# Two feed-forward layers behind a short convolution: turns moved behind the third down, a fold split around a gate, copies of the input's halves on two engines

## The edit

On TensorE the turn of a segment moves from behind the first down to behind the third, in all segments but two (`LATE_TURNS`), and up 4 then comes straight behind down 0. On VectorE the last addition of the fold moves from ahead of step 1's `gate_lo` to behind the gate of step 2, and the last convolution step moves from step 1 to step 2 or 3. The copies of the input's halves are split: ACT copies the high parts (`spread_hi`) and VectorE the low ones (`spread_lo`), each straight behind the operations that make these parts. The ACT and VectorE work on a turn moves from step 3 to step 5. The fold waits for the low parts of the next input, and up 0 of a segment for both kinds of copies.

```diff
--- before.py
+++ after.py
@@ -64,8 +64,8 @@
         turn = [("turn", s)] if NEXT_X[s] is not None or Y_OUT[s] is not None else []
         early, late = ([], turn) if s in LATE_TURNS else (turn, [])
         before = [[("down", -2)], [("down", -1)]] if s else [[], []]
-        return ([("up", 0)] + before[0] + [("up", 1)] + before[1] + [("up", 2), ("up", 3), ("down", 0)] + early
-                + [("down", 1), ("up", 4), ("down", 2), ("up", 5), ("down", 3), ("up", 6), ("down", 4)] + late
+        return ([("up", 0)] + before[0] + [("up", 1)] + before[1] + [("up", 2), ("up", 3), ("down", 0), ("up", 4),
+                ("down", 1), ("up", 5), ("down", 2)] + early + [("down", 3), ("up", 6), ("down", 4)] + late
                 + [("up", 7), ("down", 5)])
 
 
@@ -171,7 +171,8 @@
         x_turned = sem("x_transposed")
         x_hi_done = sem("x_hi_done")
         x_lo_done = sem("x_lo_done")
-        x_ready = sem("x_parts_ready")
+        x_hi_spread = sem("x_hi_spread")
+        x_lo_spread = sem("x_lo_spread")
 
         h_ready = sem("h_ready")
         u_ready = sem("u_ready")
@@ -311,6 +312,14 @@
                     last = act.activation(rest[:, :, h * P:(h + 1) * P], hb[pair][h * REST:(h + 1) * REST, :, QC:QC + P],
                                           ACT.Copy)
                 last.then_inc(x_hi_done, 1)
+
+            def spread_hi(s):
+
+                x = X[s % 2]
+                act.wait_ge(x_hi_done, 2 * s + 2)
+                act.activation(x[HP:P, 1, 0, :], x[0:HP, 0, 0, :], ACT.Copy)
+                act.activation(x[0:HP, 1, 0, :], x[HP:P, 0, 0, :], ACT.Copy)
+                act.activation(x[HP:P, 2, 0, :], x[0:HP, 2, 0, :], ACT.Copy).then_inc(x_hi_spread, 1)
 
             def staged_hi(s):
 
@@ -388,12 +397,15 @@
                         out_hi(7)
                     if LAYER[s] == 0 and s > 1 and j == 2 and CHUNK[s] + 1 < NCH:
                         exp_of(CHUNK[s] + 1)
-                    if NEXT_X[s] is not None and j == (6 if s in LATE_TURNS else 3):
+                    if NEXT_X[s] is not None and j == (6 if s in LATE_TURNS else 5):
                         x_hi(s + 1, PAIR[("turn", s)])
-                    if Y_OUT[s] is not None and j == 3:
+                        spread_hi(s + 1)
+                    if Y_OUT[s] is not None and j == 5:
                         y_out(Y_OUT[s], PAIR[("turn", s)])
                     if s + 1 < SEGS and LAYER[s + 1] == 1 and j == 4:
                         staged_hi(s + 1)
+                    if s + 1 < SEGS and LAYER[s + 1] == 1 and j == 5:
+                        spread_hi(s + 1)
 
             LAYER_END = [s for s in range(SEGS) if LAYER[s] == 0]
 
@@ -402,6 +414,7 @@
             out_hi(0)
             in_hi(1)
             x_hi(0, PAIR[("first turn",)])
+            spread_hi(0)
             for s in range(SEGS):
                 segment(s)
             fold(SEGS - 1)
@@ -497,22 +510,20 @@
                 dve.tensor_tensor(X[s % 2][0:REST, 2, 1, :], stage_rest[:, :], X[s % 2][0:REST, 2, 0, :].bitcast(fp32),
                                   ALU.subtract).then_inc(x_lo_done, 1)
 
-            def x_spread(s, turned):
+            def spread_lo(s, turned):
 
                 x = X[s % 2]
-                dve.wait_ge(x_lo_done, 2 * s + 1)
-                dve.tensor_copy(x[HP:P, 1, :, :], x[0:HP, 0, :, :])
-                dve.tensor_copy(x[0:HP, 1, :, :], x[HP:P, 0, :, :])
                 dve.wait_ge(x_lo_done, 2 * s + 2)
                 if turned is not None:
                     dve.wait_ge(turned_taken, turned + 1)
-                dve.tensor_copy(x[HP:P, 2, :, :], x[0:HP, 2, :, :]).then_inc(x_ready, 1)
+                dve.tensor_copy(x[HP:P, 1, 1, :], x[0:HP, 0, 1, :])
+                dve.tensor_copy(x[0:HP, 1, 1, :], x[HP:P, 0, 1, :])
+                dve.tensor_copy(x[HP:P, 2, 1, :], x[0:HP, 2, 1, :]).then_inc(x_lo_spread, 1)
 
             def fold(s):
                 dve.wait_ge(half_out, s * 2 + 1)
-                if s + 2 <= SEGS:
-
-                    dve.wait_ge(x_ready, min(s + 2, SEGS))
+
+                dve.wait_ge(x_lo_done, 2 * min(s + 2, SEGS))
                 if LAYER[s] == 0:
                     dve.tensor_tensor(stage[:, :], ym[1][:, :], fold_main[:, :], ALU.add)
                 else:
@@ -524,6 +535,9 @@
                 upper = fold_rest[REST:P, :]
                 dve.tensor_tensor(fold_sum[:, :], yr[1][0:REST, :], fold_rest[0:REST, :], ALU.add).then_inc(y_summed, 1)
                 dve.tensor_tensor(upper, yr[1][REST:P, :], upper, ALU.add).then_inc(y_free, 1)
+
+            def fold_end(s):
+                upper = fold_rest[REST:P, :]
                 dve.wait_ge(y_summed, s + 1)
                 dve.wait_ge(y_free, s + 1)
                 if LAYER[s] == 0:
@@ -557,15 +571,17 @@
 
             IN_FIRST = {0: (2, 3, 4, 5, 6), 1: (7, 8), 2: (9, 10), 3: (11, 12), 4: (13, 14), 5: (15, 16), 6: (17, 18)}
             IN_SECOND = {2: (0, 1), 3: (2, 3, 4, 5), 4: (6, 7), 5: (8, 9), 6: (10, 11), 7: (12, 13)}
-            IN_THIRD = {0: (14,), 1: (15,), 2: (16,), 3: (17,), 4: (18,)}
+            IN_THIRD = {0: (14,), 2: (15,), 3: (16,), 4: (17,), 5: (18,)}
             IN_UP = {0: (0, 1), 2: (2, 3, 4, 5, 6), 3: (7, 8, 9), 4: (10, 11), 5: (12, 13), 6: (14, 15), 7: (16,)}
-            IN_DOWN = {0: (17,), 1: (18,)}
+            IN_DOWN = {0: (17,), 3: (18,)}
 
             def segment(s):
                 for j in range(PR):
                     gate_of(s, j)
                     if s and j == 1:
                         fold(s - 1)
+                    if s and j == 2:
+                        fold_end(s - 1)
                     if s == 0:
                         conv_ops(1, IN_FIRST.get(j, ()))
                     if s == 1:
@@ -601,16 +617,14 @@
                     if s == 2 and j == 0:
                         out_lo(7)
                     if NEXT_X[s] is not None:
-                        at = 6 if s in LATE_TURNS else 3
-                        if j == at:
+                        if j == (6 if s in LATE_TURNS else 5):
                             x_lo(s + 1, PAIR[("turn", s)])
-                        if j == at + 1:
-                            x_spread(s + 1, TURNS.index(("turn", s)))
+                            spread_lo(s + 1, TURNS.index(("turn", s)))
                     if s + 1 < SEGS and LAYER[s + 1] == 1:
                         if j == 4:
                             staged_lo(s + 1)
                         if j == 5:
-                            x_spread(s + 1, None)
+                            spread_lo(s + 1, None)
 
             conv_ops(0, range(SOFT + 4))
             in_lo(0)
@@ -620,11 +634,12 @@
             in_lo(1)
             conv_ops(0, range(SOFT + 10, CONV))
             x_lo(0, PAIR[("first turn",)])
-            x_spread(0, 0)
+            spread_lo(0, 0)
             conv_ops(1, (0, 1))
             for s in range(SEGS):
                 segment(s)
             fold(SEGS - 1)
+            fold_end(SEGS - 1)
 
         @block.tensor
         def _(pe):
@@ -671,7 +686,8 @@
             def up(s, j):
                 n = s * PR + j
                 if j == 0:
-                    pe.wait_ge(x_ready, s + 1)
+                    pe.wait_ge(x_hi_spread, s + 1)
+                    pe.wait_ge(x_lo_spread, s + 1)
                 if s in (0, 2) and j % JP == 0:
                     pe.wait_ge(in_lo_done, LAYER[s] * PIECES + j // JP + 1)
                 pair_free(("up", n))
```

## What the kernel has to compute

```python
# x: 2 x 4096 x 192; weight_gen: 2 x 4096 x 8 heads x 7 taps; w_in 192 x 2048, w_out 2048 x 192 (two sets)
w = exp(weight_gen - max over taps); w = w / (sum over taps + 1e-9)
x_pad = concatenate([6 zero rows, x], axis=1)                  # causal window of 7 rows
out[b, s, h, :] = sum over k of w[b, s, h, k] * x_pad[b, s + k, h, :]      # 24 channels per head
x = out.reshape(8192, 192)
h = x @ w_in1;  x = maximum(0.01 * h, h) @ w_out1              # layer 0
h = x @ w_in2;  r = maximum(h, 0);  y = (r * r) @ w_out2       # layer 1
```

## The kernel as it stood

| | us |
|---|---|
| median of 3 runs | 1222.02 (1221.64 to 1227.66) |
| the profiled execution, its own time | 1222.94 |
| its span | 1221.2 |
| PE busy | 1161.5 (95%) |
| PEld (weight load) busy | 993.0 (81%) |
| DVE busy | 888.6 (73%) |
| ACT busy | 610.2 (50%) |

### One profiled run, no edit

How to read it: one execution, slowest core, us unless ns; L and a number is a source line. 1 busy time by engine, 2 the same in 40 slices (tenths; PEclk the granted TensorE clock), 3 DMA queues, 4 the chain that set the end, 5 groups by cost and what they waited for, 6 DMA issues and landing times.

```text
span 1221.2 us, 22495 instructions
## 1 busy us (share of the span) xinstructions
PE 1161.5 (95%) x10112; PEld 993.0 (81%) x10112; DVE 888.6 (73%) x1048; ACT 610.2 (50%) x721; POOL 3.8 (0%) x11
## 2 busy tenths in 40 slices
PE   0989899999999999999999999999999999999997
PEld 0789798897878989787897988988787897878885
DVE  6869687776877768787776877768787776874574
ACT  1645454545555454454545555454454545555543
POOL 1000000000000000000000000000000000000000
PEclk9999999999999999999999999999999999999999
DMA  8210101010010100101010010100101010000000
GB/s 198 66 53 1 36 15 37 14 35 3 14 37 14 37 1 14 37 14 37 14 36 3 14 37 14 37 1 14 37 14 37 14 37 1 14 1 14 1 1 26
DMA packets 15232, 31.57 MB, mean 26 GB/s; under 512 B 1572, under 2 KB 10914, under 8 KB 15136
## 3 DMA queue, kind: packets, MB, share of 16 engines
q1 hardware_dynamic: 15136, 30.14, 7.7%
HBM read 23.84 MB, written 6.29 MB: 25 GB/s over the span
## 4 chain that ended last, share of the span: by engine, by line
PE 81%; DVE 12%; ACT 3%; issue 3%; DMA 1%; SPq 0%; DVEq 0%; ACTq 0%
PE h_pair L684 39%; PE y_main_psum L703 25%; PE y_rest_psum L707 17%; DVE g L546 3%; DVE g_lo L555 2%; ACT g_hi L355 1%; DVE x_window L526 1%; DVE tap_product L466 1%; DVE x_window L525 1%; ACT x_window L324 1%; DVE conv_out L477 1%; DVE conv_out L471 1%; DVE x_window L517 1%; DMA x_window<-in_x_dram 1%; DVE conv_rest L474 1%
## 5 line engine op out<-in xcount | busy, mean ns | idle before, releaser
L684 PE MATMUL h_pair<-x_parts,w_in_parts 64*128 64x512 f32 x4608 | 585.8, 395 | 19.7 <-DVE x_parts L509 12.7
L684 PEld LDWEIGHTS h_pair<-x_parts,w_in_parts 64*128 64x128 f32 x4608 | 467.7, 186 | 100.7 <-DVE x_parts L509 13.8
L555 DVE TENSOR_TENSOR g_lo<-g,g_hi 128x1024 fp32r<-128x1024 f32 x256 | 312.8, 1222 | 171.9 <-ACT g_hi L355 111.4
L703 PE MATMUL y_main_psum<-g_hi,w_out_parts 64*128 64x512 f32 x2048 | 431.7, 394 | 0.4 <-DVE g_lo L555 0.4
L343 ACT ACTIVATE g_hi<-h_pair 128x1024 fp32r<-128x1024 f32 x128 | 131.6, 1028 | 244.0 <-PE h_pair L684 244.0
L703 PEld LDWEIGHTS y_main_psum<-g_hi,w_out_parts 64*128 64x128 f32 x2048 | 221.1, 185 | 32.5 <-DVE g_lo L555 1.3
L355 ACT ACTIVATE g_hi<-g 128x1024 fp32r<-128x1024 f32 x128 | 135.8, 1061 | 216.7 <-DVE g L546 216.7
L707 PE MATMUL y_rest_psum<-g_lo,w_out_parts 64*128 64x512 f32 x1024 | 217.7, 392 | 0.0
L703 PE MATMUL y_main_psum<-g_lo,w_out_parts 64*128 64x512 f32 x1024 | 217.3, 391 | 0.0
L707 PE MATMUL y_rest_psum<-g_hi,w_out_parts 64*128 64x512 f32 x1024 | 216.9, 391 | 0.0
L546 DVE SCALAR_TENSOR_TENSOR g<-h_pair,u 128x1024 f32<-128x1024 f32 x128 | 156.5, 1223 | 55.1 <-ACT u L349 53.6
(11 more groups left out here) (49 smaller groups left out, 406.9 us busy)
## 6 DMA issues: line engine op xcount, KB each, us to landing
x_window<-in_x_dram SPq DMA_DIRECT2D x14, 960.0 KB, 4.6
out_dram<-raw_w_in SPq DMA_DIRECT2D x16, 384.0 KB, 2.3
raw_w_out<-in_moe_w_out_dram SPq DMA_DIRECT2D x16, 192.0 KB, 3.1
tap_logits<-in_weight_gen_dram SPq DMA_DIRECT2D x16, 112.0 KB, 4.6
raw_w_in<-in_moe_w_in_dram SPq DMA_DIRECT2D x8, 192.0 KB, 3.3
raw_w_in<-in_moe_w_in_dram SPq DMA_DIRECT2D x24, 64.0 KB, 2.7
x_window<-in_x_dram SPq DMA_DIRECT2D x1, 768.0 KB
x_window<-in_x_dram SPq DMA_DIRECT2D x2, 283.5 KB
```

The lines of the kernel that those rows point to most:

```text
L555: dve.tensor_tensor(GL[n % 4][:, :, :], gate[n % 2][:, :, :], GH[n % 4][:, :, :].bitcast(fp32), ALU.subtract).then_inc(glo_ready, 1)
L684: last = pe.matmul(h[:, i, :], w[r, slot, a, c], v[r, slot, b, :], start=first, stop=end)
L703: return pe.matmul(ym[rows][:, :], w[r, c], g[r, i, :], start=start, stop=stop)
```

## Timing with the edit

Run time went down by 2.6%.

The kernel after the change takes 1191.55 us (median of 4 runs, 1191.39 to 1192.59), against 1222.95 us for the kernel before on the same chip (median of 4 runs, 1221.64 to 1227.66). The ratio is 0.9738, with a 95% interval of 0.9711 to 0.9766. The profiled execution took 1191.39 us, with a span of 1189.6 us.

A forecast was written before the change was run, and what follows sets the result against it. TensorE, 95% busy, was taken to set the time, so only its gaps could be won: 14 to 19 us in layer-1 segments, 10 at late turns, 1 at the start. From 25 to 30 us, the lower end gave 1197 us, range 1190 to 1205.

The forecast's parts named there:

- both move behind the gate, which then ends about 1.8 us sooner: Layer-1 segments, VectorE: last fold addition and last convolution step go behind the gate, ending it about 1.1 us before the down.
- finds its pair long free: Steady layer-1 segment: the input turn, moved behind the third down, no longer waits the 0.64 us for VectorE's gate.
- The steady segments: 13 steady layer-1 segments: two TensorE waits for gates, 0.64 and 0.43 us, go; 14 us, up to 19 us.
- the refill behind each gap: Layer-1 segments: the up behind a gap took 2.36 us, a steady one 2.10; winning this too gives up to 19 us.
- The late turns: Two late turns: earlier copies shared by ACT and VectorE cut waits of 3.10 and 4.66 us, clock back; 10 us.
- Waits of 0.5 and 0.1 us: Two late turns: what TensorE would still wait for the last copy after the change, about 0.5 and 0.1 us.
- The start: Kernel start: the three copies shrink from 2.1 to about 1.1 us, worth 1 us.
- The strongest case for no gain: ACT's copies delay u and gates; an up in 30 segments waits 1 us: about 1225 us; chances 0.04 within 0.5%, 0.01 slower.

The follow-up runs named there:

- the fold split alone: The kernel before with only the last fold addition moved behind the gate of step 2; turns, convolution steps and copies unchanged: 1211.99 us, ratio 0.9915.

## Afterwards

### Why the prediction was right

The prediction was 1197 us with a range of 1190 to 1205 and a chance of 0.95 for faster: a sum of 25 to 30 us, of which it took the lower end. The measured 1191.55 us lies in the range and 5.5 us below the point. The kernel got 31.4 us faster (31.6 us by the spans of the two profiled executions), more than the upper end of the sum.

**Main cause.** TensorE was the limit before and after, busy for 95% and 97% of the span. 20 of the 31.6 us come from 13 steady layer-1 segments. In each, TensorE stood idle twice for a gate of VectorE, 0.64 us ahead of the turn and 0.43 us ahead of up 4; both gaps are gone, since the first gate now comes 1.7 us earlier and an up stands where the turn stood ahead of the second, and a segment fell from 37.37 to 35.81 us. 9.7 us come from the two late turns (segments 0 and 2), where TensorE stood idle for 3.10 and 4.66 us until the input's halves were copied, with a lower granted clock behind it; these waits are now 0.84 and 0.41 us, and the clock stays up.

**How the two gaps hang together.** Count from ACT's first fold copy, which stands once in each segment:

| us after the fold copy | before | kernel before, only the last fold addition moved | kernel after, VectorE's order as before | after |
|---|---|---|---|---|
| gate of step 2 ends | 6.98 | 6.20 | 6.99 | 5.26 |
| its first user on TensorE starts | 7.14 (turn) | 6.34 (turn) | 7.04 (up 4) | 6.13 (up 4) |
| gate of step 3 ends | 10.47 | 9.68 | 10.47 | 8.75 |
| its first user starts | 10.53 (up 4) | 9.74 (up 4) | 11.57 (up 5) | 10.54 (up 5) |
| the segment takes | 37.37 | 36.59 | 36.66 | 35.81 |

These lines of the kernel before show one such segment (339.30 is the fold copy, 345.06 and 348.56 are gates 2 and 3):

```profile
339.30 0.60 ACT L324 ACTIVATE x_window<-y_main_psum 128x512 f32<-128x512 f32 x1 [1.31 <-PE y_rest_psum L707]
...
345.06 1.22 DVE L546 SCALAR_TENSOR_TENSOR g<-h_pair,u 128x1024 f32<-128x1024 f32 x1
...
345.17 0.40 PE L703 MATMUL y_main_psum<-g_lo,w_out_parts 64*128 64x512 f32 x2
345.40 0.40 PE L707 MATMUL y_rest_psum<-g_lo,w_out_parts 64*128 64x512 f32 x2
...
346.32 1.06 ACT L355 ACTIVATE g_hi<-g 128x1024 fp32r<-128x1024 f32 x1 [3.89 <-DVE g L546]
347.29 1.01 ACT L349 ACTIVATE u<-h_pair 128x1024 f32<-128x1024 f32 x1
...
347.41 1.23 DVE L555 TENSOR_TENSOR g_lo<-g,g_hi 128x1024 fp32r<-128x1024 f32 x1 [1.12 <-ACT g_hi L355]
348.56 1.22 DVE L546 SCALAR_TENSOR_TENSOR g<-h_pair,u 128x1024 f32<-128x1024 f32 x1
...
352.02 0.40 PE L703 MATMUL y_main_psum<-g_hi,w_out_parts 64*128 64x512 f32 x2
```

TensorE is ready for the user of gate 2 at about 6.3 us: the last matmul of the first down starts at 6.10 (345.40), and in this stream the next one starts 0.23 us later. Gate 2 came at 6.98 because VectorE ran the last fold addition and the last convolution step first; that is the first gap. Gate 3 follows gate 2 by 3.5 us in every column: gate 2's result goes through its high part on ACT (1.06 us), then its low part and gate 3 on VectorE (1.23 and 1.22 us). `u` of the next step, also on ACT, is done at 348.30, 0.26 us before gate 3 starts, and doesn't hold it. With the turn in front, only a turn and one down stand between gate 2's user and gate 3's user, together 2.8 us, which is too little for these 3.5 us; that is the second gap, and an earlier gate 2 doesn't close it, since both sides move together. With up 4 taking the turn's place, an up and a down stand there (4.5 us), and gate 3 comes 1.8 us before it is needed. So each gap had a remedy of its own. The kernel before with only the last fold addition moved behind gate 2 took 1211.99 us, and the changed kernel 1203.04 us with VectorE's old order and 1200.94 us with the turns put back behind the first down, against 1221.87 us before on that chip. The first two gain 0.78 and 0.70 us a segment, which nearly adds up to the 1.55 us of both.

**Point by point.**

- The fold addition and the convolution step "both move behind the gate, which then ends about 1.8 us sooner": right, 1.72 us. But not all of it was needed. With the fold addition put back ahead of gate 2 the changed kernel took 1192.02 us, and with the convolution steps put back 1191.75 us, the same as the 1191.55 us with both moved, within the spread of the runs. Each of the two alone brings gate 2 to 6.2 us or before (6.05 with the convolution steps moved, 6.20 with the fold split); only with neither does up 4 wait.
- The turn, behind the third down, "finds its pair long free": right, no turn waits for a gate. But for the second gap, the 0.43 us ahead of up 4, the prediction gave no reason beside the earlier gate. With the earlier gate alone that gap stayed in each segment; it goes because an up and a down now stand between the users of gates 2 and 3, and this part of the mechanism was not in the prediction.
- The steady segments, "13 x 1.06 = 14 us, and up to 19 us if the refill behind each gap goes too": the term was undersized, and this is the step that put the point too high. It measured 20.15 us, 1.55 us a segment. The lower end was taken because the idle time that the trace lists could have been all there was. The runs show otherwise: with one gap of 0.43 us left a segment cost 0.78 us more than with none, and with one of 0.55 us 0.85 us more. So a gap cost about 0.3 us beyond its listed idle time (0.24 us on average for the two together). The listed idle time counts from the modelled end of a matmul, but in a full stream the next one starts 0.16 us before that end (each takes 0.39 us and they start 0.23 apart): that is 0.16 us of it. And from the start of the up behind the second gap to the next down's first matmul it is 2.19 us (349.83 to 352.02), where a steady up takes 2.10: another 0.1. The rest, 0.1 us or less, is not explained by any run. The prediction took the refill from 2.36 against 2.10 us, 0.26 us a gap. That gives 17 us with one gap a segment and 21 us with two, so its 19 us doesn't follow from it.
- The late turns, "4 + 6 = 10 us": right, 3.70 us up to the fold copy of segment 1 and 5.95 us in segment 2, 9.65 in all. 6.5 us of it are idle time (the waits fell from 3.10 and 4.66 to 0.84 and 0.41 us) and 2.8 us are clock (the up behind each takes 2.36 us instead of 3.79 and 3.76). Waits of 0.5 and 0.1 us had been forecast; the three VectorE copies in a row, taken as 0.35 us each, take 0.42, which is 0.2 of the 0.3 us missed.
- The credit for the late turns was open in the prediction. With all copies on VectorE at the new place the kernel took 1193.55 us, with waits of 1.56 and 1.15 us. So the place, straight behind the subtractions instead of behind the next step's gate and low part, gave some 8 of the 10 us, and the second engine 1.5 us at the two turns. At the second late turn of the kernel before, the last subtraction ended at 140.44 us and the first copy started at 144.07. No run moved the copies alone; but the waits stayed at 3.11 and 4.67 us with the fold split alone, and at 0.84 and 0.38 us with the turns put back in the changed kernel, so neither of these is behind them.
- The start, "worth 1 us": 0.7 us. The step from the first turn to the first up takes 5.18 to 5.19 us in the five traces with the copies on two engines and 5.87 to 5.94 in the three with all on VectorE. It doesn't show in the two kernels compared, since the first convolution ended 0.74 us later in the trace after, so the first up started at 29.16 us, against 29.11 before. That end varies from run to run (TensorE waited 23.0 to 25.0 us for it in the eight traces).
- The strongest case for no gain, the copies on ACT pushing the gates behind the ups, did not come: with the copies on ACT or without, the 13 segments take 35.81 us.
- Left out of the sum: 0.75 us in segment 31, where the same kind of gap stood ahead of one more up.

The Trainium skill's page "Perfetto Trace Analysis", section "Tensor Engine Instruction (MATMUL, LD_WEIGHTS)", says that the end of a matmul is estimated by the profiler and not observed; the traces here agree, with modelled ends 0.16 us behind the start of the next matmul, and with 1.55 us won where 1.07 us of idle time were listed. The Trainium skill's page "TensorE: Matmul & The Clock Gate", section "Step-by-step: what each phase is for", says that in a stream the drain of one matmul is hidden behind the next one's fill, and that a single isolated matmul can't hide it; the 0.3 us beyond each gap may be of this kind, but no run here measures the drain by itself.

### What to carry to other kernels

Where one engine is busy all the time but for short gaps, take for each gap the time at which its releaser ends and the time at which the busy engine would be ready, counted from one common event. Two gaps in a row on one chain don't close together where the second releaser follows the first by more (3.5 us here) than the busy engine has to do between the two users (2.8 us): an earlier first releaser moves the second one and its user alike, and the second gap needs more work put in between. A listed idle time of a few tenths of a microsecond on TensorE was here the lower bound of what the gap cost, and once the releaser comes in time, moving it further ahead brings nothing.

### What the hardware showed that was not expected

Behind an idle time of 3.10 and 4.66 us on TensorE the granted clock was down for the next up. These are busy times and the clock (PEclk) of the two ups in the kernel before:

```profile
68.50:72.40 3.90, 3.88 (x22) 3.11 (x24) 0.00 (x0) 0.05 (x1) 0.00 (x0) 0.59 0.00 0
146.20:150.00 3.80, 3.78 (x20) 3.03 (x22) 0.77 (x2) 0.00 (x0) 0.00 (x0) 0.58 0.00 0
```

A mean of 0.59 is for the most part the lower of the two levels (1.2 GHz), and it made each of these ups 1.4 us longer (3.79 and 3.76 us against 2.36). Behind idle times of 0.84 and 1.56 us at the first of these turns, in the kernel after and with all copies on VectorE, the clock stayed at 1.00 (2.4 GHz). So over a third of what the first late turn gave back and a quarter of the second was clock and not waiting.

Halving a copy did not halve its time: on VectorE 0.69 us for 64x1024 and 0.42 us for 64x512, while ACT took 0.63 us for its 64x512. So handing half of each copy to ACT took 0.7 to 0.8 us off the three copies in a row, and not the 1 us that half the time would give.
